# Pairing the output blocks of a fused two-layer MLP, and moving the inverse rms to another queue and a later unit

**Profiler page.** One profiled execution on the slowest core, in us unless ns is written; L12 is line 12 of the kernel. 1 busy time (PEld: TensorE's weight loads), 2 busy tenths in 40 slices (PEclk: granted clock), 3 DMA queues, 4 the chain that ended last, 5 costly groups with the idle time before them and its releaser, 6 DMA issues.

```text
span 1222.1 us, 18966 instructions
## 1 busy us (share of the span) xinstructions
PE 1148.4 (94%) x6584; PEld 997.9 (82%) x6584; DVE 786.3 (64%) x1663; ACT 555.9 (45%) x1023; POOL 245.6 (20%) x297
## 2 busy tenths in 40 slices
PE   4899999997869989999999999999999999999997
PEld 3666666665558978999999999889989999899996
DVE  5788788786767767654575446777866545654542
ACT  4787777776545333442233222454334322432222
POOL 4787787785700000000000000000000000000000
PEclk9999999998989999999999999999999999999999
DMA  6444444443176647562737543397666745555431
GB/s 164 90 115 120 107 116 116 106 116 91 31 258 238 236 178 273 233 247 82 288 138 268 217 171 138 120 344 251 226 246 226 259 153 209 179 194 223 152 131 51
DMA packets 79333, 216.92 MB, mean 177 GB/s; under 512 B 27680, under 2 KB 42016, under 8 KB 70048
## 3 DMA queue, kind: packets, MB, share of 16 engines
q1 hardware_dynamic: 79104, 215.71, 52.0%
q10 hardware_dynamic: 160, 0.30, 0.1%
HBM read 148.93 MB, written 58.20 MB: 169 GB/s over the span
## 4 chain that ended last, share of the span: by engine, by line
PE 79%; DVE 7%; ACT 4%; DMA 4%; issue 3%; POOL 2%; SPq 1%; DVEq 0%; POOLq 0%
PE psum L722 13%; PE psum L723 12%; PE psum L724 12%; PE psum L620 7%; PE psum L641 5%; PE psum L591 4%; PE psum L763 4%; PE psum L764 4%; PE psum L761 4%; PE psum L749 4%; PE psum L748 4%; PE psum L747 4%; ACT probs_t L877 3%; DVE h_raw L1242 1%; DMA r<-rstd 1%
## 5 line engine op out<-in xcount | busy, mean ns | idle before, releaser
L722 PE MATMUL psum<-xs,w_ring 128*128 128x384 f32 x1008 | 346.6, 344 | 23.7 <-DVE three_sum L1242 6.0
L723 PE MATMUL psum<-xs,w_ring 128*128 128x384 f32 x1008 | 343.1, 340 | 0.0
L724 PE MATMUL psum<-xs,w_ring 128*128 128x384 f32 x1008 | 341.7, 339 | 0.0
L722 PEld LDWEIGHTS psum<-xs,w_ring 128*128 128x128 f32 x1008 | 190.4, 189 | 47.8 <-DVE silu L1242 11.7
L723 PEld LDWEIGHTS psum<-xs,w_ring 128*128 128x128 f32 x1008 | 190.5, 189 | 8.2
L724 PEld LDWEIGHTS psum<-xs,w_ring 128*128 128x128 f32 x1008 | 190.6, 189 | 0.0
L983 ACT ACTIVATE h_hi<-h_raw 128x384 fp32r<-128x384 f32 x144 | 75.6, 525 | 249.8 <-DVE h_raw L1273 136.3
L1130 DVE TENSOR_REDUCE neg_max<-psum 128x1 f32<-128x576 f32 x144 | 108.6, 754 | 61.7 <-PE psum L591 61.6
L591 PE MATMUL psum<-k_stack,q_stack 128*128 128x288 f32 (+2 forms) x672 | 128.2, 322 | 17.9 <-DVE q_stack L1117 10.1
L972 ACT ACTIVATE silu<-silu 128x384 f32<-128x384 f32 x108 | 56.5, 523 | 171.6 <-DVE silu L1242 171.6
L620 PE MATMUL psum<-ident,probs 128*128 128x128 f32 x656 | 110.2, 290 | 22.4 <-ACT probs_t L877 20.8
(11 more groups left out here) (91 smaller groups left out, 1681.4 us busy)
## 6 DMA issues: line engine op xcount, KB each, us to landing
w_ring<-w_parts SPq DMA_DIRECT2D x48, 1792.0 KB, 7.4
w_parts<-w_ring SPq DMA_DIRECT2D x24, 1792.0 KB, 6.8
wo_raw<-wo SPq DMA_DIRECT2D x36, 512.0 KB, 7.8
k_raw<-kT SPq DMA_DIRECT2D x30, 288.0 KB, 4.5
q_stack<-q_split SPq DMA_DIRECT2D x60, 144.0 KB, 2.5
w_raw<-wg SPq DMA_DIRECT2D x12, 512.0 KB, 7.9
w_raw<-wv SPq DMA_DIRECT2D x12, 512.0 KB, 8.2
y<-stage SPq DMA_DIRECT2D x3, 1536.0 KB, 7.2
```

The costliest lines, as they stand in the source:

```text
L722: pe.matmul(dst, w_hi, x_hi, start=(fresh and k == 0), stop=False, skip_group_check=True)
L723: pe.matmul(dst, w_hi, x_lo, start=False, stop=False, skip_group_check=True)
L724: mm = pe.matmul(dst, w_lo, x_hi, start=False, stop=(k == 1), skip_group_check=True)
```

**Timings so far.**

| what | value |
|---|---|
| time, median of three runs | 1222.53 us (1222.16 to 1222.64) |
| the profiled execution's own time | 1224.25 us |
| its span | 1222.1 us |
| granted TensorE clock, mean | 0.989 |
| TensorE busy, whole span | 1148.4 us (94%) |
| TensorE busy, 900 to 1000 us | 98.88 of 100 us |
| VectorE busy, 900 to 1000 us | 54.85 of 100 us |
| ScalarE busy, 900 to 1000 us | 34.75 of 100 us |
| inverse rms of the second chunk: store issued at, until landed | 420.53 us, 14.3 us |
| its load: issued at, until landed | 434.84 us, 4.2 us |
| inverse rms of the third chunk: store issued at, until landed | 570.6 us, 8.2 us |
| its load: issued at, until landed | 578.8 us, 6.1 us |
| one scaling of 128x384 on VectorE (line 1170) | 0.61 us |

**Task.**

```python
attn = threshold_softmax(q @ k.T / 8, tau) @ v     # 4 batches, 8 heads, 576 x 64
x = attn.transpose(0, 2, 1, 3).reshape(2304, 512)
xn = x / sqrt(mean(x * x, -1) + 1e-6) * rms_g      # first layer only
y = (silu(xn @ w_gate1) * (xn @ w_val1)) @ w_out1  # 512 -> 1536 -> 512
out = (silu(y @ w_gate2) * (y @ w_val2)) @ w_out2
```

**Change tried.**

- PLACES has a fourth kind. Units in which weights for the next unit are made keep the old places, under the name "making"; the others have the new "middle", with the output blocks in pairs (3,3,6,6,9,9,12,12 and 2,2,4,4,...,12,12). The last unit of a chunk has pairs (first layer) or groups of three (second layer).
- The store of the inverse rms is issued by ScalarE in unit 3, where it waits for the value; the load stays with sync, behind the first weight transfer of that unit.
- ScalarE rounds row block 0 of the output weights before, and row block 1 right after, the first of the later silus; before, each stood after one silu.
- VectorE's first scalings, (0,0) to (0,3), stood in the second half of unit 3. Now (0,0) and (0,1) stand at the end of unit 3, (0,2) and (0,3) in unit 4, where the other four already were.

```diff
-PLACES = ({"first": (0, 0, 1, 1, 2, 3, 5, 6), "middle": (2, 3, 5, 6, 8, 9, 11, 12),
-           "last": (3, 5, 8, 9, 10, 11, 13, 13)},
-          {"first": (-1, -1, -1, -1, -1, -1, 2, 3, 4, 5, 6, 7), "middle": tuple(range(2, 14)),
-           "last": (3, 5, 7, 8, 9, 10, 11, 12, 12, 13, 13, 13)})
+PLACES = ({"first": (0, 0, 1, 1, 2, 3, 5, 6), "making": (2, 3, 5, 6, 8, 9, 11, 12),
+           "middle": (3, 3, 6, 6, 9, 9, 12, 12), "last": (3, 3, 6, 6, 10, 10, 13, 13)},
+          {"first": (-1, -1, -1, -1, -1, -1, 2, 3, 4, 5, 6, 7), "making": tuple(range(2, 14)),
+           "middle": (2, 2, 4, 4, 6, 6, 8, 8, 10, 10, 12, 12),
+           "last": (3, 3, 3, 6, 6, 6, 10, 10, 10, 13, 13, 13)})
...
             def spread_rstd(K):                       # sync
-                sp.wait_ge(s_rstd, K + 1)
-                with nc.allow_non_contiguous_dma("768 tokens, once a chunk"):
-                    sp.dma_start(r1.rearrange("t p -> p t"), rstd[:, :]).then_inc(s_r1, 16)
                 sp.wait_ge(s_r1, 16 * K)
                 sp.dma_start(rstd_all, r1...partition_broadcast(P)).then_inc(s_rstd_all, 16)
...
+                weights_ahead(2 * U + 2)              # sync, per unit
                 if u == 3 and K < CHUNKS - 1:
                     spread_rstd(K + 1)
-                weights_ahead(2 * U + 2)
...
-                kind = "first" if u == 0 else "last" if u == FU - 1 else "middle"
+                kind = ("first" if u == 0 else "last" if u == FU - 1
+                        else "making" if made(2 * U + 2) else "middle")
...
+            def store_rstd(K):                        # ScalarE
+                act.wait_ge(s_rstd, K + 1)
+                with nc.allow_non_contiguous_dma("768 tokens, once a chunk"):
+                    act.dma_start(r1.rearrange("t p -> p t"), rstd[:, :]).then_inc(s_r1, 16)
...
+                if scaled:                            # ScalarE, u == 3 and K < CHUNKS - 1
+                    store_rstd(K + 1)
+                out_rows_hi(U, 0)
                 silu_rest(U, 1)
-                out_rows_hi(U, 0)
+                out_rows_hi(U, 1)
...
                 silu_rest(U, 2)
-                out_rows_hi(U, 1)
...
                 if u == 4 and norm:                   # VectorE, first half of unit 4
-                    normalise_next(K + 1, 1, 0)
+                    normalise_next(K + 1, 0, 2)
+                    normalise_next(K + 1, 0, 3)
...
-                if u == 3 and norm:                   # VectorE, before hidden_first and
-                    normalise_next(K + 1, 0, 0)       # further on in unit 3, (0, 0) to (0, 3)
...
+                if u == 3 and norm:                   # VectorE, end of unit 3
+                    normalise_next(K + 1, 0, 0)
+                    normalise_next(K + 1, 0, 1)
```

More of the change, by code:

```diff
@@ L1018, in unit @@
                 norm = u == 1 and K < CHUNKS - 1
+                scaled = u == 3 and K < CHUNKS - 1
                 ends = u == FU - 1 and K < LAST
@@ L1370, in unit @@
                 if u == 4 and norm:
-                    normalise_next(K + 1, 1, 1)
+                    normalise_next(K + 1, 1, 0)
                 if diffs:
@@ L1380, in unit @@
                 if u == 4 and norm:
-                    normalise_next(K + 1, 1, 2)
+                    normalise_next(K + 1, 1, 1)
                 if diffs:
@@ L1391, in unit @@
                 if u == 4 and norm:
-                    normalise_next(K + 1, 1, 3)
+                    normalise_next(K + 1, 1, 2)
                 if diffs:
@@ L1409, in unit @@
                     sum_squares(K + 1, 5)
-                if u == 3 and norm:
-                    normalise_next(K + 1, 0, 0)
+                if u == 4 and norm:
+                    normalise_next(K + 1, 1, 3)
                 if U == 0:
@@ L1417, in unit @@
                     part_sum(2 * U + 3, 0)
-                if u == 3 and norm:
-                    normalise_next(K + 1, 0, 1)
                 sum_three(U, 1)
@@ L1429, in unit @@
                     input_lo(K + 1, 0)
-                if u == 3 and norm:
-                    normalise_next(K + 1, 0, 2)
                 quadrant(U, 1, 2)
@@ L1438, in unit @@
                     input_lo(K + 1, 1)
-                if u == 3 and norm:
-                    normalise_next(K + 1, 0, 3)
                 quadrant(U, 1, 3)
```

**Predicted.** From 370 us on TensorE was taken as the bound nearly everywhere, so only its gaps and its switches between products and output blocks count. 3.5 + 5 + 3 - 2 = 9.5 us gave 1213 us, range 1206 to 1220 us.

**After the run.** Change in run time: -1.5%.

The changed kernel took 1205.2 us (median of four runs, 1203.65 to 1206.59) against 1222.59 us for the kernel before on the same chip: a ratio of 0.9854, with a 95% interval of 0.9839 to 0.9870. That is 17.4 us less, where 9.5 us were forecast, and it lies just under the stated range. The profiled execution took 1203.65 us, its span is 1201.5 us, and TensorE was busy for 95% of it.

A forecast was written before the change was run, and what follows sets the result against it.

The forecast's parts named there:

- Three causes: From 370 us on: later use of the inverse rms row 3.5 us, rounding one row ahead of the silu 5 us, paired blocks 3 us.
- this mechanism: Silu, rounded row, remainder, next quadrant: a 2.27 us turn against 1.76 us for product plus block; removing one turn credited 5 us.
- the stop of 4.6 us: Unit 3 of chunk 0: a product stands 4.6 us while VectorE waits for the row's store and load; credited 3.5 us.
- the broadcast might land too late: Unit 3: later scalings give the transfers some 8 us more, but spill and weight load go ahead of the broadcast; 3.5 us credited.
- the two more scalings there: Unit 4 of the first chunk: two more scalings of about 0.6 us, within the 2 us given back.
- A pair saves about 0.05 us: Two blocks 1.39 us and product 1.04 against 1.76 for block and product; six pairs in eight units, half elsewhere: 3 us.
- longer runs of products on two banks: Runs of three to five products, each bank to be emptied within 1.04 us; with unit 4's scalings, 2 us given back.
- 1226 us: Strongest opposing case: longer runs wait for emptying in some 22 changed units, 0.6 us each, 13 us; slower given chance 0.07.

**Why the prediction was right in its direction and too small.**

The change made the kernel faster by 17.4 us (1222.59 to 1205.2 us), where 9.5 us were forecast. After attention the two layers run in six chunks of six units; a unit is fourteen products on TensorE (0 to 13), with the output blocks of the unit before between them, and VectorE or ScalarE must empty a product's PSUM bank before the next but one can start. Three causes were named and all three were there. The unit sums of the traces (units 1 to 35 of the two layers: 847.72 us before, 830.58 us after, 17.1 us less) tell their sizes.

**Main cause: ScalarE rounds the output rows ahead of the silu.** Put alone into the kernel before, this order took units 1 to 35 from 847.72 to 839.41 us, 8.3 us, and the run to a ratio of 0.9935. Before, each quadrant of the gate (a quarter of its result, which VectorE adds up from a product and so empties the bank) waited for a turn over two engines (silu and then rounding on ScalarE, remainder on VectorE), 2.27 us long; VectorE stood 62.2 us for the rounded rows in all, and 0.5 us with the new order. The forecast had this mechanism and credited 5 us. The step that failed is the size: it added up the waits that the trace lists for TensorE (six, 3.6 us) and guessed the rest. The list counts only the gap beyond a modelled end, and matmul records overlap (0.34 us long, 0.17 us apart). Start times show what it leaves out: in the last units of the first layer products 7 and 8 took 2.19 and 1.16 us instead of 1.05, which is 1.25 us where the list has 0.93 to 0.96; and in the other units of the first layer they took about 1.14 and 1.16 us, with the new order 1.07 and 1.05, with no wait listed at all. With the old order put back into the changed kernel the list of waits stayed the same row for row, and the units took 4.9 us more.

**Second: VectorE scales the next chunk later.** The inverse rms goes out to DRAM and comes back before VectorE can scale with it. Put alone into the kernel before, the later scalings took units 1 to 35 to 841.99 us, 5.7 us; taken out of the changed kernel together with the moved transfers, they cost 6.6 us. The forecast credited 3.5 us. Two steps of it failed. It took the stop of 4.6 us for the whole cost; but behind the stop TensorE's granted clock was 0.53 for 3.5 us, and the next product and block took 1.65 us more than at the full clock. And it gave back about 1 us because the broadcast might land too late; in the changed kernel's trace it lands just in time: issued by sync at 429.97 us, it took 8.1 us, to 438.06, and the first scaling starts at 438.32 without waiting. What was given back in unit 4, 0.7 us with the later scalings alone, has another cause than the two more scalings there that the forecast named: the two scalings at the end of unit 3 (1.14 us) hold up VectorE's first sum of unit 4, and TensorE waits 1.07 us for it.

**Third, and small: the groups of blocks.** With the old places and all else new, units 1 to 35 took 833.04 us, so the groups are worth 2.5 us on top of the rest. A pair saves about 0.05 us as forecast: six of the eight middle units of the second layer took 22.92 instead of 23.20 us each, with six pairs in a unit, and the other two gained as much. Without the earlier rounding the groups would have been worth 841.99 - 835.44 = 6.6 us: 841.99 us with the later scalings alone, 835.44 us with all but the rounding. They too put slack behind product 6 in the last units; the two remedies share one stop, and the second to come finds most of it gone.

So the order of size depends on what is already there. Rounding and groups together are worth 841.99 - 830.58 = 11.4 us: 9.0 and 2.5 us if the rounding comes first, 6.6 and 4.9 us if the groups do. Taken out of the changed kernel one at a time, the later scalings cost most (6.6 us), then the rounding (4.9 us), then the groups (2.5 us). What the groups alone would do in the kernel before is not shown.

**What was given back, and where.** The forecast took 2 us off for longer runs of products on two banks and for the scalings in unit 4, and gave 1226 us as the time if those runs should wait. They do not: from product 4 on, those of the regrouped units take 1.04 to 1.07 us each. What was given back lies elsewhere: the regrouped last unit of a first-layer chunk has two output blocks fewer from product 7 on, so the first output block of the next chunk comes earlier, while VectorE, which splits the inputs of that chunk at the time, is no sooner done with `h_lo`, a part of the block's input. In the first units of the second and third chunk the first product and the wait behind it took 1.80 instead of 1.05 us, in that of the fourth 2.47 instead of 1.38; in the last two chunks it stayed at 1.07. The first units cost 2.1 us in all, and 2.7 us of it came back when the old places were restored, more than the whole, because the earlier rounding gains there.

```profile
487.35 0.47 PE L745 MATMUL psum<-h_hi,wo_hi 128*128 128x512 f32 x1 [0.59 <-DVE h_lo L1286]
```

This is the changed kernel's timeline of TensorE at the start of the second chunk: the block waits for VectorE's `h_lo`.

**What did nothing: the other queue.** With the store and load of the inverse rms put back on sync, ahead of the weight transfers, and the later scalings kept, units 1 to 35 took 830.59 us against 830.58. The store took 13.7 us there and 13.0 us on ScalarE's queue. No run had the other queue with the early scalings, so that it would gain nothing there either is not shown.

The sum in the terms of the forecast: rounding 8.3 us (5 credited), scalings 5.7 (3.5 credited), groups 2.5 with what they give back (3 credited, 2 taken off), together 16.5 of the 17.1 us by which units 1 to 35 fell. The other 0.6 us belong to the scalings: with the rounding already in, they take the units from 839.41 to 833.04 us, 6.4 us instead of 5.7. The stop that they remove cost more there, since the two products and the block behind it took 2.3 us longer at the lower clock, against 1.65 us in the kernel before.

**What to carry to other kernels.**

Where matmul records overlap, price small slips from start to start, piece by piece against an undisturbed piece: a list of waits shows the large stops and can hide the small ones that every unit pays (here 4.9 us without a change in any row). Price a stop of the matmul engine with what follows it: look at the granted clock behind it before you take the wait for the whole cost. And when a transfer is late, first move its use to where it has landed anyway; moving its issue to another queue can be worth nothing.

**What the runs showed of the hardware that was not expected.**

- After a stop of 4.64 us TensorE's granted clock was 0.53 for 3.5 us, the lower of its two levels (1.2 of 2.4 GHz) nearly throughout, and 1.65 us went there. The same stop cost 2.3 us behind it in the kernel with the new rounding alone (a stop of 4.49 us) and 2.6 us in the changed kernel with the rms parts put back (4.75 us). After stops of 0.93 to 0.96 us, in the last units of the first layer, the next output block took 1.04 to 1.05 us, its full pace.
- A store of 768 numbers of 4 bytes, transposed on its way, took 12.6 to 14.3 us in unit 3 of the first chunk over the eight kernels, beside weight transfers of 1.8 MB and 0.5 MB, and 7.0 to 8.5 us for the third chunk, where in the kernel before it took 8.2 us although the DMA engines were busy for a share of only 0.04. The three kernels that issue it from ScalarE have the lowest values of both ranges (12.6 to 13.0 and 7.0 to 7.3 us).
- In the middle units of the second layer a product between single blocks took 1.06 us and one behind a pair 1.04, and a second block 0.69 us after a first of 0.70. Behind a group of three blocks, in the last units, the first product took 1.07 us and the next two 1.04.
